# Attention scores as four 64x64 products a unit, without zeros in q, on a fused attention and two-layer FFN kernel

**Profile.** The page is one execution under the profiler, slowest core; times in us unless marked ns, Lnnn a source line. Parts: engine busy times, 40 slices in busy tenths (PEclk is TensorE's granted clock), DMA queues, the critical chain, the costliest instruction groups (busy, mean ns, idle before and its releaser), DMA issues.

```text
span 659.6 us, 8805 instructions
## 1 busy us (share of the span) xinstructions
PE 620.9 (94%) x3000; PEld 488.3 (74%) x3000; DVE 509.3 (77%) x949; ACT 289.6 (44%) x617; POOL 299.7 (45%) x384
## 2 busy tenths in 40 slices
PE   5798889999997999999999949999999999999995
PEld 2555667777785888888888838888888888888884
DVE  3858886888888777788888677777777777777775
ACT  1766874333334333343333452444454444544442
POOL 3946675999222222256999934222222222222221
PEclk9987999999998999999999988999999999999999
DMA  8868561332000000012233110000010000100001
GB/s 246 226 166 212 157 180 40 97 95 65 0 1 0 1 1 0 1 32 79 82 97 95 57 39 1 0 2 0 1 65 0 1 0 2 65 0 1 0 1 64
DMA packets 42380, 35.83 MB, mean 54 GB/s; under 512 B 14880, under 2 KB 31264, under 8 KB 42336
## 3 DMA queue, kind: packets, MB, share of 16 engines
q1 hardware_dynamic: 42336, 35.27, 18.6%
HBM read 30.93 MB, written 3.15 MB: 52 GB/s over the span
## 4 chain that ended last, share of the span: by engine, by line
PE 28%; DVE 27%; issue 23%; ACT 9%; POOL 6%; DMA 3%; SPq 2%; POOLq 0%; ACTq 0%; DVEq 0%
PE ps L504 12%; POOL g_lo L383 6%; DVE tmp_b L737 6%; DVE tmp_a L733 5%; PE ps L463 4%; PE ps L465 4%; PE ps L464 4%; DVE tmp_b L735 4%; ACT tmp_b L606 4%; DVE g_raw L721 4%; DVE tmp_b L739 3%; ACT tmp_b L604 3%; DMA q_t<-q_t_dram 2%; PE ps L419 2%; PE ps L428 1%
## 5 line engine op out<-in xcount | busy, mean ns | idle before, releaser
L383 POOL TENSOR_TENSOR g_lo<-g_raw,g_hi 128x512 fp32r<-128x512 f32 x95 | 126.5, 1331 | 303.5 <-ACT g_hi L581 286.9
L463 PE MATMUL ps<-x_hi,win_hi 128*128 128x512 f32 x384 | 151.1, 393 | 0.0
L464 PE MATMUL ps<-x_lo,win_hi 128*128 128x512 f32 x384 | 150.5, 392 | 0.0
L465 PE MATMUL ps<-x_hi,win_lo 128*128 128x512 f32 x384 | 150.4, 392 | 0.0
L620 ACT ACTIVATE tmp_a<-tmp_b,bias_two 128x512 f32<-128x512 f32 x48 | 34.8, 725 | 145.8 <-DVE tmp_b L766 145.8
L751 DVE TENSOR_SCALAR tmp_b<-tmp_b 128x512 f32<-128x512 f32 x48 | 51.5, 1073 | 58.9 <-ACT tmp_b L616 58.9
L604 ACT ACTIVATE tmp_b<-tmp_b 128x512 f32<-128x512 f32 x48 | 30.4, 633 | 127.8 <-DVE tmp_b L739 127.8
L504 PE MATMUL ps<-wout_hi,g_hi 128*128 128x512 f32 x188 | 75.4, 401 | 10.9 <-DVE x_lo L713 8.4
L463 PEld LDWEIGHTS ps<-x_hi,win_hi 128*128 128x128 f32 x384 | 72.2, 188 | 16.3
L465 PEld LDWEIGHTS ps<-x_hi,win_lo 128*128 128x128 f32 x384 | 72.1, 188 | 16.3
L464 PEld LDWEIGHTS ps<-x_lo,win_hi 128*128 128x128 f32 x384 | 72.1, 188 | 16.0
(11 more groups left out here) (71 smaller groups left out, 1046.1 us busy)
## 6 DMA issues: line engine op xcount, KB each, us to landing
stage_in<-w_in_dram SPq DMA_DIRECT2D x32, 256.0 KB, 2.6
stage_out<-w_out_dram SPq DMA_DIRECT2D x32, 256.0 KB, 2.6
v_win<-v_dram SPq DMA_DIRECT2D x24, 192.0 KB
k_t<-k_t_dram SPq DMA_DIRECT2D x8, 384.0 KB, 4.6
q_t<-q_t_dram SPq DMA_DIRECT2D x24, 128.0 KB, 3.6
v_rows<-v_dram SPq DMA_DIRECT2D x12, 256.0 KB, 5.4
out_dram<-stage_out SPq DMA_DIRECT2D x6, 256.0 KB, 2.0
out_dram<-stage_in SPq DMA_DIRECT2D x6, 256.0 KB, 2.4
```

Source lines behind the costliest of these rows:

```text
L383: nc.gpsimd.tensor_tensor(g_lo[m % 3][:], g_raw[m % 2][:], g_hi[m % 3][:].bitcast(F32), ALU.subtract).then_inc(g_lo_done, 1)
L463: nc.tensor.matmul(dst, win_hi[c][:, k, :], x_hi[t][:, k, :], start=(k == 0), stop=False)
L464: nc.tensor.matmul(dst, win_hi[c][:, k, :], x_lo[t][:, k, :], start=False, stop=False)
L465: last = nc.tensor.matmul(dst, win_lo[c][:, k, :], x_hi[t][:, k, :], start=False, stop=(k == KD - 1))
```

**Old kernel.**

| what | value |
|---|---|
| median of 3 runs | 660.91 us (660.22 to 661.99) |
| the profiled execution's own time, its span | 661.28 us, 659.6 us |
| TensorE matmul busy over the span | 620.9 us (94%) |
| VectorE, ScalarE, GpSimd busy | 509.3, 289.6, 299.7 us |
| DMA packets over the span | 42380, of them 14880 under 512 B |
| attention stage, by the timeline | start to about 102 us |
| TensorE clock and DMA share, 25 to 50 us | 0.93, 0.75 |
| the same, 50 to 75 us | 0.86, 0.71 |
| the same, 75 to 100 us | 1.00, 0.64 |

**Task.**

```python
B, H, S, D = 2, 8, 768, 64; block, window = 32, 16
k_sum = k.reshape(B, H, nb, block, D).max(axis=3)          # 24 summary keys
v_sum = v.reshape(B, H, nb, block, D).mean(axis=3)
scores_l = where(|i - j| < window, scale * q @ k.T, -1e9)
scores_s = scale * q @ k_sum.T + log(block)
a = softmax(concat([scores_l, scores_s]));  x = a @ concat([v, v_sum])   # -> 1536 x 512
h = x @ w_in;  x = (h * cos(h)) @ w_out                    # 512 -> 2048 -> 512
h = x @ w_in2; out = (h * tanh(softplus(h))) @ w_out2
```

**Modification.** The queries lie in SBUF as they come from memory: one load a group in place of two, each partition's 512 numbers in one piece, no zeros between. The scores of a unit are four products, one for each head and block, whose stationary operand has 64 rows (the head's dimensions) and 64 columns (the block's queries). A head's scores lie in one PSUM bank, its two blocks on the two halves of the partitions, so the mask, the maximum, the exponential and the transposes go by head where they went by block; the mask is built in eight steps where it took four. A unit's scores take two banks, and two units are in flight where there were three; the transposes have one bank in place of two.

```diff
-MASK_STEPS = 1 + 1 + 4
+MASK_STEPS = 1 + 1 + 8
-    SCORE_BANKS = 3
+    SCORE_SLOTS = 2
-            q_t = [at(f"q_t{i}", [P, NP, 2, 2, QB]) for i in range(2)]
+            q_t = [at(f"q_t{i}", [P, NP, P]) for i in range(2)]
-        def s_bank(u, i):
-            return ps[:, (0, 1, 6)[u % SCORE_BANKS], i * P:i * P + KC]
+        def s_bank(u, h):
+            return ps[:, ((0, 1), (6, 2))[u % SCORE_SLOTS][h], 0:KC]
         def pt_bank(u):
-            return ps[0:KC, 2 + u % 2, 0:2 * P]
+            return ps[0:KC, 3, 0:2 * P]
...
-                for h in range(2):
-                    sp.dma_start(q_t[g % 2][h * D:(h + 1) * D, :, :, h, :],
-                                 qT[g // GB, h * D:(h + 1) * D, g % GB, :, :].rearrange("r p (i s) -> r p i s", i=2)).then_inc(q_in[g % 2], 16)
+                sp.dma_start(q_t[g % 2][:], qT[g // GB, :, g % GB, :, :]).then_inc(q_in[g % 2], 16)
...
-                for h in range(2):
-                    m = mask[h * QB:(h + 1) * QB, :, NS:KC]
-                    ins = nc.gpsimd.affine_select(out=m, in_=m, compare_op=ALU.is_ge, fill=MASKED, base=REACH - 1,
-                                                  pattern=[[-side * REACH, 3], [side, WIN]], channel_multiplier=-side)
+                for i, k0, k1, offset in ((0, 0, 2, 0), (0, 2, 3, 1), (1, 0, 1, 1), (1, 1, 3, 1)):
+                    m = mask[i * QB:(i + 1) * QB, k0:k1, NS:KC]
+                    ins = nc.gpsimd.affine_select(out=m, in_=m, compare_op=ALU.is_ge, fill=MASKED,
+                                                  base=REACH - 1 - side * REACH * offset,
+                                                  pattern=[[-side * REACH, k1 - k0], [side, WIN]], channel_multiplier=-side)
...
-                if u < 2 * NP and p == 0:
-                    pe.wait_ge(q_zero, g + 1)
                 if p == 0:
-                    pe.wait_ge(q_in[g % 2], 32 * (g // 2 + 1))
+                    pe.wait_ge(q_in[g % 2], 16 * (g // 2 + 1))
                 pe.wait_ge(keys_ready, u + 1)
-                if u >= SCORE_BANKS:
-                    pe.wait_ge(masked, 2 * (u - SCORE_BANKS + 1))
-                for i in range(2):
-                    queries = q_t[g % 2][:, p, i, :, :].rearrange("r h q -> r (h q)")
-                    last = nc.tensor.matmul(s_bank(u, i), queries, keys_t[u % KEY_BUFS][:, i, :],
+                if u >= SCORE_SLOTS:
+                    pe.wait_ge(masked, 2 * (u - SCORE_SLOTS + 1))
+                for h, i in ((0, 0), (1, 1), (0, 1), (1, 0)):
+                    dims, rows = slice(h * D, (h + 1) * D), slice(i * QB, (i + 1) * QB)
+                    last = nc.tensor.matmul(s_bank(u, h)[rows, :], q_t[g % 2][dims, p, rows], keys_t[u % KEY_BUFS][dims, i, :],
                                             start=True, stop=True)
...
-                if u >= 2:
-                    pe.wait_ge(pt_sb, u - 1)
-                for i in range(2):
-                    last = nc.tensor.transpose(pt_bank(u)[:, i * P:(i + 1) * P], probs[u % PROB_BUFS][:, i, :], ident[:])
+                if u >= 1:
+                    pe.wait_ge(pt_sb, u)
+                for h in range(2):
+                    last = nc.tensor.transpose(pt_bank(u)[:, h * P:(h + 1) * P], probs[u % PROB_BUFS][:, h, :], ident[:])
...
-            def zero_q(i):
-
-                nc.vector.memset(q_t[i][0:D, :, :, 1, :], 0.0)
-                nc.vector.memset(q_t[i][D:P, :, :, 0, :], 0.0).then_inc(q_zero, 1)
```

More of the change, by code:

```diff
@@ L160, in attention_ffn @@
         vrow_in = [sem(f"vrow_in{c}") for c in range(V_CHUNKS)]
-        q_zero = sem("q_zero")
         vwin_in = [sem(f"vwin_in{i}") for i in range(2)]
@@ L441, in weigh_values @@
                         last = nc.tensor.matmul(o_part(g, p, i, h), v_win[g % 2][:, i, p * P + h * D:p * P + (h + 1) * D],
-                                                probs_t[u % PROB_T_BUFS][:, i, h * QB:(h + 1) * QB], start=True, stop=True)
+                                                probs_t[u % PROB_T_BUFS][:, h, i * QB:(i + 1) * QB], start=True, stop=True)
                 last.then_inc(o_mm, 1)
@@ L547, in copy_probs_t @@
                     act.wait_ge(o_mm, u - PROB_T_BUFS + 1)
-                nc.scalar.copy(probs_t[u % PROB_T_BUFS][:].rearrange("k i q -> k (i q)"), pt_bank(u)).then_inc(pt_sb, 1)
+                nc.scalar.copy(probs_t[u % PROB_T_BUFS][:].rearrange("k h q -> k (h q)"), pt_bank(u)).then_inc(pt_sb, 1)
             def copy_vsum(b):
@@ L645, in sum_keys, with mask_scores @@
                                         AX_X, ALU.max).then_inc(ksum_done, 1)
-            def zero_q(i):
-                nc.vector.memset(q_t[i][0:D, :, :, 1, :], 0.0)
-                nc.vector.memset(q_t[i][D:P, :, :, 0, :], 0.0).then_inc(q_zero, 1)
-            def mask_scores(u, i):
-                if i == 0:
+            def mask_scores(u, h):
+                if h == 0:
                     if u >= PROB_BUFS:
@@ L657, in mask_scores @@
                     dve.wait_ge(scores_mm, u + 1)
-                blk = 2 * (u // NP % GB) + i
-                kind = 0 if blk == 0 else 2 if blk == S // QB - 1 else 1
-                nc.vector.tensor_tensor_reduce(out=probs[u % PROB_BUFS][:, i, :], in0=s_bank(u, i), in1=mask[:, kind, :],
+                gb = u // NP % GB
+                kind = 0 if gb == 0 else 2 if gb == GB - 1 else 1
+                nc.vector.tensor_tensor_reduce(out=probs[u % PROB_BUFS][:, h, :], in0=s_bank(u, h), in1=mask[:, kind, :],
                                                scale=-SCALE, scalar=BIG, op0=ALU.add, op1=ALU.min,
-                                               accum_out=negmax[:, u % PROB_BUFS, i:i + 1]).then_inc(masked, 1)
+                                               accum_out=negmax[:, u % PROB_BUFS, h:h + 1]).then_inc(masked, 1)
             def total_step(u):
@@ L682, in x_lo_part @@
                                         ALU.subtract).then_inc(x_lo_done, 1)
-            zero_q(0)
             sum_keys(0, 0)
-            zero_q(1)
             dve.wait_ge(mask_step, MASK_STEPS)
```

**Estimate beforehand.** The prediction took no one engine to bound attention, but a chain of waits through query and key loads and round TensorE, VectorE and ScalarE; feed-forward, bound by TensorE, keeps its length. Sum: 660.9 - 5.5 + 0.5 = 656 us, range 650 to 662.

**Effect.** New time over old: 1.0103, so slower.

The changed kernel takes 669.22 us (668.28 to 670.46, 4 runs) where the kernel before took 661.45 us (660.22 to 663.56, 4 runs): ratio 1.0103, 95% interval 1.0071 to 1.0136. It is slower. Six runs more in a later job gave 669.21 us and 1.0098 (1.0059 to 1.0136). Ratios and intervals leave out a run that is over 1.5% above the fastest of its own kernel.

What follows compares the result with a forecast made beforehand.

Steps and rivals of the forecast that it cites:

- about nothing over 48 units: Attention's score products: new ones taken as 0.65 us a unit against about 0.63 us before, the ring hiding a part.
- the 1 us of gain from less time at half clock: Attention: 1 us gained from less half clock behind the load stalls, counted within the 5.5 us.
- The length of the products: A unit's scores as eight matmuls of 120 moving columns: 0.5 us if overlapping, about 0.7 us if little; taken 0.65 us.
- The load term: Attention's query loads, one piece a group: 5.5 us gained, from 2.5 us start, 2 us middle, 1 us half clock.
- The waits for late queries in the middle: Mid-attention, two late query loads cost TensorE about 2 us each on overlapping matmuls and weight loads; 2 us gain counted.
- The 2.5 us for the start: Start of attention, where first loads of queries and keys share DMA engines: 2.5 us gain counted.
- The banks, for which I gave 0.5 us: Attention's PSUM banks: two score slots cost nothing; the single transpose bank's earlier wait for ScalarE's copy may cost 0.5 us.
- The way to slower that I named: Score matmuls not overlapping, weight loads exposed, about 0.9 us a unit, TensorE the bound: 668 us; slower by over 0.3%: 0.14.

**Why the prediction was wrong.**

I forecast 656 us, faster, and the kernel takes 669.2 us, slower by 1.0%. The main cause is TensorE's clock. In attention the changed kernel spends about 68 us at half clock (1.2 GHz) where the kernel before spent about 10. The four small products take 0.37 us a unit at full clock where the two large ones took about 0.6, but with the clock held at full a unit takes about 1.58 us, paced mainly by VectorE (up to 9.1 of 10 us busy, while TensorE waited), so the time saved turns into waiting; after such waits the clock falls, and at half clock TensorE's own turn of scores, transposes and value products takes 1.85 us, longer than that pace. A faster product made the stage slower. That idle time is what brings the clock down is shown by adding work: with each score product simply done twice the clock stayed at 2.4 GHz throughout attention and the kernel took 658.3 and 659.4 us in two jobs; with a useless 120-column product a unit it took 659.4 us, though five of its twelve runs took 665.2 to 672.1 us; without either it takes 669.2 us.

The sizes fit. In the kernel with the products done twice the value products of the last unit begin 12.1 us earlier (97.30 us against 109.41 us). From the 24th to the 48th unit the changed kernel took 1.91 us a unit, all of it but the last microseconds at half clock, and the other 1.58 us: 24 x 0.33 = 8 us. The first stretch at half clock, up to the 10th unit, cost 3.2 us more. Against the kernel before, which was itself at half clock from 58.6 to 65.4 us, the changed kernel is level at the 21st unit and ahead by 2 us at the 24th; it loses 8.7 us from there to the 48th (45.9 us against 37.2), which is the measured loss and a little more.

Point by point:

- The step that failed is the sentence that products of about the old length would cost "about nothing over 48 units", together with the 1 us of gain from less time at half clock. I treated the clock as something that only a late load disturbs, and a TensorE that works less as at worst neutral. The runs showed in its place that shorter products bring about 58 us more at half clock and, with their banks, a loss of about 10.9 us. The profile before held the warning: its clock was 0.86 in 50 to 75 us. It fell there in a stretch, 55 to 60 us, in which TensorE was busy only 2.53 of 5 us.
- The length of the products was also wrong, in the other direction: I took 0.65 us a unit, they take 0.37. Four products of 120 columns on four quarters of the array overlap. Doing all four twice added 0.23 us, while three more copies of one of them, all on one quarter, added 0.59 us. The Trainium skill, TensorEngine Tiling (Array Packing), Key Properties, says that different tiles can execute weight loads and matmuls in parallel; the two numbers agree with that.
- The load term had the right sign and half the size. I counted 5.5 us; the one-piece load without zeros, put alone into the kernel before, gave 2.6 us (0.5 to 4.6). The waits for late queries in the middle did go, from 2.3 us on weight loads to 0.3 us. The 2.5 us for the start did not come: the first scores waited 5.9 us for queries before and 6.1 us for gathered keys after, and the first value products began at 18.84 us before and 19.25 us after. TensorE was in the value sums, which follow the load of the value rows (5.87 us on the chain), until 14.7 us before and 15.4 us after, whatever the queries did. The mask's longer making does not look like the reason: with the load alone, and the mask in its old four steps, the first value products began at 19.60 us, and in the changed kernel with all products done twice, and eight steps, at 18.51 us.
- The banks, for which I gave 0.5 us, came out at 1.0046 (1.0004 to 1.0087) when changed alone. That is 3 us at the middle of a wide interval, with 2.8 us of new waits for ScalarE's copy and a clock of 0.973 in its profiled run, where the kernel before has 0.982. How much of this the changed kernel pays is not shown.
- The way to slower that I named, eight matmuls that do not overlap, gave 668 us, near the measured time, by chance only: it is refuted as a mechanism, since the products overlap and got shorter.

The parts add up within their intervals: -2.6 us for the load alone and +10.9 us for the products with their banks alone (672.3 us, ratio 1.0165), together +8.3 us; measured +6.8 us as a ratio of 1.0103. The feed-forward stage took 556.6 us before and 559.1 us after from the last value products, but it varied from 556.0 to 559.6 us over the kernels run, so of that stage only its first products, still at half clock until about 107.7 us, can be put down to the change.

Why TensorE stays low so long is seen but not explained. At half clock the small products fill it wholly (10.00 of 10 us busy in 75 to 85 us) and the clock does not rise. It rose at 39.5 us, behind the 512-column products of the value sums that began at 35.5 us, and at 107.7 us, behind the first 512-column products of the feed-forward stage at 103.8 us. Neither the large columns nor the large score products are what it takes, though. With only the first two products of a unit done twice, the clock fell once in attention and was back after 3.4 us, before any 512-column product. With the 128x128 score products the stays without a 512-column product were 3.4 us (the kernel before with the one-piece load), 6.8 us (the kernel before, from 58.6 us) and 13.7 us (the kernel before with the tighter banks, TensorE again busy 10.00 of 10 us). The longest, 20 to 24 us and then 48 us, are those of the changed kernel, of the same with the old loads and of the same with the four products in another order.

The Trainium skill, TensorE: Matmul & The Clock Gate, Part 1, says that the low clock is the default and activity releases it. The falls here, each behind or within waits of TensorE, agree (in the changed kernel the second came at about 59.9 us, behind waits of 1.29 and 0.56 us for VectorE). But waits alone do not tell when it falls: the kernel before waited 1.20 and 0.60 us for VectorE between 15.8 and 18.5 us and kept its full clock there. And that TensorE reads as fully busy for over 40 us at half clock is not what one would expect from it by the profile's busy share. What in the changed kernel's work keeps the clock down is open. For the first microseconds the clock row is no guide either: it reads 1.00 up to 15 us, but the changed kernel's first score products, at 6.1 us, took 0.68 us, the length that they have at half clock (0.44 us at full), so 68 us counts from 15 us on only.

**What to carry to other kernels.**

Before shortening TensorE's work in a stage that another engine paces, look at the granted clock of that stage and at what a turn of TensorE takes at half clock: here 1.11 us at full clock was far under the pace of 1.58 us a unit and 1.85 us at half clock over it, so a saving of about 0.2 us a unit cost 1%. If the clock already dips in the stage, spend saved TensorE time on work that is needed later, or as a test on a repeated product that fits in the slack; a repeat of the products that added 0.23 us a unit held the clock in both traces kept and was free, an added product of 0.3 us was free in seven runs of twelve, and one of 0.5 us was already a bound. Merge small loads anyway: of 14880 packets under 512 B 2400 were left and the late waits in mid-stage nearly went, though that was worth only 2.6 us.

**What the runs showed that was not expected.**

- Adding work shortened the kernel: 669.2 us with the products once, 658.3 us with them twice.
- Half clock under full load: from 65 to 105 us of the changed kernel, 9.7 to 10.0 of each 10 us busy by the records at a clock of 0.50; and with large score products too, from 59.1 to 72.7 us of the kernel before with the tighter banks.
- A clock that came back after 3.4 us on small products alone, with two of the four done twice.
- Three copies of each small product took 1.54 us a unit, two 0.60 us, one 0.37 us. The step from two to three is four times that from one to two.
- A 128x128 product of 240 float32 columns took 0.51 us, and one of 120 columns about 0.3 us, at full clock.
- Repeats on one quarter of the array alone (a unit's first product done four times) held the clock at 1.00 as well as time on all of it.
